# Rows and rectified rows of the expert tiles turned by 32x32 transposes on VectorE

## What was changed

For the tiles of the loop (and the last one's rows) the rows are loaded in four transfers by feature block into `zy`, with one transfer for gate and output row, and turned by one VectorE instruction that transposes 32x32 blocks. The rectified rows of each half are stored to a DRAM tensor `turning`, loaded back in another layout into `zh`, and turned by VectorE into `ht`. So that the order of features agrees, the rows of `w1` and `w2` are loaded in another order, and the transposes that stay on TensorE take strided columns. The table value of a tile's start is now read at the top of ScalarE's body.

```diff
@@ -33,6 +33,10 @@
 
 def third(i):
     return isinstance(i[0], int) and i[0] + i[1] == 2
+
+
+def fourth(i):
+    return isinstance(i[0], int) and i[0] + i[1] == 3
 
 
 def after(i, steps=1):
@@ -66,6 +70,7 @@
     assert F == 2048 and FE == 1024 and B * NS == P and B == 4 and HG * 4 * P == HG * S
 
     scratch = nc.dram_tensor("by_expert", (E * REG, ROW), F32).ap()
+    turning = nc.dram_tensor("turning", (2, 4, P, P), F32).ap()
 
 
 
@@ -244,6 +249,12 @@
         put = overlay(gh_at)
         hh_end = put("hh_end", [P, FT, P], F32R)
         hl_end = put("hl_end", [P, FT, P], F32R)
+        zy = put("zy", [P, 4, P])
+        yt = put("yt", [P, KT, P])
+        gt = put("gt", [P, 2])
+        put = overlay(qq_at)
+        zh = put("zh", [P, 2, 4, P])
+        ht = put("ht", [P, FT, P])
 
 
         def heads(j):
@@ -331,7 +342,8 @@
         begun = sem("begun")
         e0_rdy, e1_rdy, e2_rdy = sem("e0_rdy"), sem("e1_rdy"), sem("e2_rdy")
         tb_v, tab_rdy = sem("tb_v"), sem("tab_rdy")
-        in_yg = sem("in_yg")
+        in_yg, in_zy, in_gt, zy_t = sem("in_yg"), sem("in_zy"), sem("in_gt"), sem("zy_t")
+        h_out, in_zh, zh_t = [sem("h_out0"), sem("h_out1")], [sem("in_zh0"), sem("in_zh1")], [sem("zh_t0"), sem("zh_t1")]
         ty_t, yh_rdy, yl_rdy, gid_rdy = (sem(n) for n in ("ty_t", "yh_rdy", "yl_rdy", "gid_rdy"))
         p1_mm, hs_rdy, hh_rdy, hl_rdy, tr_t = (sem(n) for n in ("p1_mm", "hs_rdy", "hh_rdy", "hl_rdy", "tr_t"))
         p2_mm, o_rdy, o_out = sem("p2_mm"), sem("o_rdy"), sem("o_out")
@@ -342,8 +354,8 @@
         w_in_v = w_in.rearrange("(g j p) (m c) -> m g p j c", p=P, j=2, c=512)
         x_v = x.rearrange("b h (p u t) d -> b u p h (t d)", u=2, p=32)
         w_out_v = w_out.rearrange("(m j p) n -> m p j n", p=P, j=2)
-        w1_v = w1.rearrange("e d f -> (e d) f")
-        w2_v = w2.rearrange("e (m j p) n -> (e m) p j n", p=P, j=2)
+        w1_v = w1.rearrange("e (p k) f -> e p k f", k=KT)
+        w2_v = w2.rearrange("e (j p r s) n -> e j r p s n", j=2, r=2, s=2)
         scr_v = scratch.rearrange("(e r) c -> r e c", e=E)
 
         block = ctx.enter_context(nc.Block())
@@ -407,9 +419,9 @@
                     else:
                         sp.wait_ge(w_lo, first_block + (b + 1 - NSTAGE))
                     if b < KT:
-                        sp.dma_start(raw[:, b % NSTAGE], w1_v[bass.ds(e * DM + b * P, P), :]).then_inc(in_raw[b % NSTAGE], 16)
+                        sp.dma_start(raw[:, b % NSTAGE], w1_v[bass.ds(e, 1), :, b].rearrange("o p f -> (o p) f")).then_inc(in_raw[b % NSTAGE], 16)
                     else:
-                        sp.dma_start(raw_v[:, b % NSTAGE], w2_v[bass.ds(e * (BLK - KT) + (b - KT), 1)].rearrange("m p j n -> (m p) j n")).then_inc(in_raw[b % NSTAGE], 16)
+                        sp.dma_start(raw_v[:, b % NSTAGE], w2_v[bass.ds(e, 1), (b - KT) // 2, (b - KT) % 2].rearrange("o p s n -> (o p) s n")).then_inc(in_raw[b % NSTAGE], 16)
 
             sp.wait_ge(e0_rdy, 1)
             expert(sp.value_load(etab[0:1, E_FIRST:E_FIRST + 1], min_val=0, max_val=E - 1), 0)
@@ -759,7 +771,7 @@
                 if second(t):
                     pe.wait_ge(idx_rdy, RU[3] + 1)
                 for k in range(KT):
-                    mm = pe.transpose(PS[:, y_bank(t), k * P:k * P + P], yg[:, k * P:k * P + P], ident[:])
+                    mm = pe.transpose(PS[:, y_bank(t), k * P:k * P + P], yg[:, k:DM:KT], ident[:])
                 mm.then_inc(ty_t, 1)
 
             def place(t):
@@ -787,7 +799,7 @@
                 for j in js:
                     pe.wait_ge(hs_rdy, at(t, 2, j + 1))
                     for m in range(4):
-                        mm = pe.transpose(PS[:, 3 + j, m * P:m * P + P], hsb[:, (4 * j + m) * P:(4 * j + m + 1) * P], ident[:])
+                        mm = pe.transpose(PS[:, 3 + j, m * P:m * P + P], hsb[:, 512 * j + m:512 * j + 512:4], ident[:])
                     mm.then_inc(tr_t, 1)
 
             def PB(t, ms=range(FT), end=False, at_place=None):
@@ -795,7 +807,7 @@
                 early = first(t) or second(t)
                 if first(t):
                     pe.wait_ge(y_ea, len(UNITS))
-                pe.wait_ge(hl_rdy, at(t, 2, 1 if early and ms[-1] < 4 else 2))
+                pe.wait_ge(hl_rdy, at(t, 2, 1 if ms[-1] < 4 else 2))
                 if not early and not end:
                     pe.wait_ge(o_rdy, at(t))
                 if not first(t):
@@ -954,19 +966,16 @@
             pe.wait_ge(tab_rdy, 3)
             less4 = pe.value_load(etab[0:1, E_LESS4:E_LESS4 + 1], min_val=NT - 4, max_val=WT - 4)
             PA((0, 2))
-            TY((0, 3))
             PB(t1, (6, 7))
             with pe.Fori(0, less4) as i:
                 t = (i, 3)
                 here = place(t)
-                TR(after(t, -1))
                 PA(t, at_place=here)
                 prev = place(after(t, -1))
-                TY(after(t))
-                PB(after(t, -1), at_place=prev)
+                PB(after(t, -1), range(4), at_place=prev)
+                PB(after(t, -1), range(4, FT), at_place=prev)
             last = (less4, 3)
             here = place(last)
-            TR(after(last, -1))
             PA(last, at_place=here)
             prev = place(after(last, -1))
             PB(after(last, -1), (0, 1), at_place=prev)
@@ -1162,35 +1171,71 @@
                     act.wait_ge(scattered, 16 * 4 * ST)
                     act.wait_ge(scattered_z, 16)
                     start = act.value_load(etab[0:1, E_THIRD:E_THIRD + 1], min_val=0, max_val=E * REG - P)
-                else:
-                    act.wait_ge(ty_t, at(t))
+                act.dma_start(yg[:], scratch[bass.ds(start, P), :]).then_inc(in_yg, 16)
+
+            def start_of(t):
+                return act.value_load(tab[0:1, bass.ds(at(t, 1, T_START), 1)], min_val=0, max_val=E * REG - P)
+
+            def load_turned(t, start):
+                if not fourth(t):
+                    act.wait_ge(zy_t, at(t, 1, -3))
                     act.wait_ge(gid_rdy, at(t))
-                    start = act.value_load(tab[0:1, bass.ds(at(t, 1, T_START), 1)], min_val=0, max_val=E * REG - P)
-                act.dma_start(yg[:], scratch[bass.ds(start, P), :]).then_inc(in_yg, 16)
+                for q in range(4):
+                    act.dma_start(zy[32 * q:32 * q + 32],
+                                  scratch[bass.ds(start, P), q * P:q * P + P].rearrange("(t i) c -> i t c", i=32)).then_inc(in_zy, 16)
+                act.dma_start(gt[:], scratch[bass.ds(start, P), GATE:GATE + 2]).then_inc(in_gt, 16)
 
             def whi(base, b, slot):
                 act.wait_ge(in_raw[b % NSTAGE], base * (16 // NSTAGE) + (b // NSTAGE + 1) * 16)
                 a.activation(WH[:, bass.ds(slot + b, 1), :].rearrange("p o n -> p (o n)"), raw[:, b % NSTAGE], ACT.Copy).then_inc(w_hi, 1)
 
             def y_hi(t):
-                act.wait_ge(ty_t, at(t, 1, 1))
+                if first(t) or second(t) or third(t):
+                    act.wait_ge(ty_t, at(t, 1, 1))
+                else:
+                    act.wait_ge(zy_t, at(t, 1, -2))
                 if not first(t):
                     act.wait_ge(p1_mm, at(t, 2))
+                if not (first(t) or second(t) or third(t)):
+                    a.activation(yh[:], yt[:], ACT.Copy).then_inc(yh_rdy, 1)
+                    return
                 a.activation(yh[:], PS[:, y_bank(t), :].rearrange("p (k m) -> p k m", k=KT), ACT.Copy).then_inc(yh_rdy, 1)
 
             def relu(t, j):
                 act.wait_ge(p1_mm, at(t, 2, j + 1))
-                if not first(t):
+                if second(t) or third(t):
                     act.wait_ge(tr_t, at(t, 2))
+                elif not first(t):
+                    act.wait_ge(h_out[j], at(t, 16, -32))
                 a.activation(hsb[:, j * 512:j * 512 + 512], PS[:, j, :], ACT.Relu).then_inc(hs_rdy, 1)
 
+            def h_store(t, j):
+                act.wait_ge(hs_rdy, at(t, 2, j + 1))
+                if not third(t):
+                    act.wait_ge(in_zh[j], at(t, 16, -32))
+                act.dma_start(turning[j].rearrange("q t c -> t q c"),
+                              hsb[:, j * 512:j * 512 + 512].rearrange("t (q c) -> t q c", q=4)).then_inc(h_out[j], 16)
+
+            def h_load(t, j):
+                act.wait_ge(h_out[j], at(t, 16, -16))
+                if not third(t):
+                    act.wait_ge(zh_t[j], at(t, 1, -2))
+                act.dma_start(zh[:, j], turning[j].rearrange("q (i t) c -> (q i) t c", t=4)).then_inc(in_zh[j], 16)
+
             def h_hi(t, j, end=False):
-                act.wait_ge(tr_t, at(t, 2, j + 1))
+                if end:
+                    act.wait_ge(tr_t, 5 + j)
+                elif first(t) or second(t):
+                    act.wait_ge(tr_t, at(t, 2, j + 1))
+                else:
+                    act.wait_ge(zh_t[j], at(t, 1, -1))
                 if second(t) and j == 0:
                     act.wait_ge(pb_half, 1)
```

(45 more changed lines are left out.)

## The computation

```python
def _moe2_ref(x, expert_emb, tau, w1, w2):
    ...
    expert_idx = np.argmax(logits, axis=1)
    ...
    for e in range(E):                       # E = 8
        mask = expert_idx == e
        ...
        h = np.maximum(x[mask] @ w1[e], 0.0)         # w1[e]: 512 x 1024
        out[mask] = gate_w[mask, None] * (h @ w2[e]) # w2[e]: 1024 x 512
```

## Baseline

| what | value |
|---|---|
| time, median of 3 runs | 656.57 us (655.91 to 656.92) |
| profiled execution: time, span | 655.07 us, 653.3 us |
| busy TensorE matmul / VectorE / ScalarE | 635.2 / 439.5 / 387.9 us |
| granted TensorE clock, mean | 0.999 |
| DMA, mean over the span | 111 GB/s, 72.73 MB |

### Its profile

How to read it: one execution, slowest core, us unless ns; L and a number is a source line. 1 busy time by engine, 2 the same in 40 slices (tenths; PEclk the granted TensorE clock), 3 DMA queues, 4 the chain that set the end, 5 groups by cost and what they waited for, 6 DMA issues and landing times.

```text
span 653.3 us, 12456 instructions
## 1 busy us (share of the span) xinstructions
PE 635.2 (97%) x4182; PEld 494.6 (76%) x4183; DVE 439.5 (67%) x694; ACT 387.9 (59%) x501; POOL 59.6 (9%) x85
## 2 busy tenths in 40 slices
PE   8899989999999999999999999999999999999996
PEld 7677756777776777776678778788888888888884
DVE  6999999997888689775769668644521641271271
ACT  3889769896678786786877473443421631261260
POOL 4100000000300001100002121100100100100101
PEclk9999999999999999999999999999999999999999
DMA  9905365100534000534000822753501441163140
GB/s 271 277 2 172 121 161 194 65 2 1 155 107 129 2 1 24 173 116 143 1 1 18 288 68 92 281 194 131 207 32 49 177 149 49 48 212 126 48 161 6
DMA packets 35303, 72.73 MB, mean 111 GB/s; under 512 B 5651, under 2 KB 5651, under 8 KB 35264
## 3 DMA queue, kind: packets, MB, share of 16 engines
q1 hardware_dynamic: 27568, 56.66, 26.8%
q0 software_dynamic: 3040, 9.13, 3.6%
q10 hardware_dynamic: 4656, 6.40, 3.3%
HBM read 60.92 MB, written 12.16 MB: 112 GB/s over the span
## 4 chain that ended last, share of the span: by engine, by line
PE 55%; DVE 21%; issue 12%; ACT 6%; DMA 2%; ACTq 1%; POOL 1%; DVEq 0%; POOLq 0%
PE PS L781 17%; PE PS L810 16%; PE PS L674 9%; PE PS L619 4%; DVE qq L1560 3%; PE PS L790 2%; DVE ww L1548 2%; DVE qq L1543 2%; ACT ww L1091 2%; DVE gl L1566 2%; PE PS L571 1%; PE PS L555 1%; PE PS L762 1%; DMA yg<-by_expert 1%; DVE WL L1415 1%
## 5 line engine op out<-in xcount | busy, mean ns | idle before, releaser
L674 PE MATMUL PS<-WH,gh 128*128 128x512 f32 x256 | 103.1, 403 | 3.2 <-DVE WL L1415 1.9
L674 PE MATMUL PS<-WH,gl 128*128 128x512 f32 x256 | 100.0, 391 | 0.0
L674 PE MATMUL PS<-WL,gh 128*128 128x512 f32 x256 | 99.7, 390 | 0.0
L1193 ACT ACTIVATE hh<-PS 128x512 fp32r<-128x512 f32 x40 | 21.9, 596 | 89.4 <-PE PS L790 86.9
L1642 DVE TENSOR_TENSOR WL<-raw,WH 128x1024 f32 (+1 forms) x48 | 56.0, 1220 | 19.3 <-ACT WH L1173 19.3
L810 PE MATMUL PS<-WH,hh 128*128 (+1 forms) x160 | 64.7, 404 | 0.0
L674 PEld LDWEIGHTS PS<-WH,gh 128*128 128x128 f32 x256 | 48.0, 188 | 21.0 <-issue 8.5
L810 PE MATMUL PS<-WH,hl 128*128 (+1 forms) x160 | 62.6, 392 | 0.0
L810 PE MATMUL PS<-WL,hh 128*128 (+1 forms) x160 | 62.4, 390 | 0.0
L1173 ACT ACTIVATE WH<-raw 128x1024 f32 (+1 forms) x48 | 47.5, 1054 | 19.9 <-issue 7.5
L1661 DVE TENSOR_SCALAR osb<-PS,gid 128x512 f32<-128x512 f32 x21 | 15.7, 749 | 64.7 <-PE PS L810 64.7
(11 more groups left out here) (278 smaller groups left out, 1240.8 us busy)
## 6 DMA issues: line engine op xcount, KB each, us to landing
raw<-in_w SPq DMA_DIRECT2D x48, 512.0 KB, 4.6
raw<-in_w_in SPq DMA_DIRECT2D x36, 512.0 KB, 5.0
yg<-by_expert ACTq DMA_DIRECT2D x22, 260.0 KB, 3.6
raw<-in_w_out SPq DMA_DIRECT2D x8, 512.0 KB, 6.4
by_expert<-junk SPq DMA_DIRECT2D x1, 2080.0 KB, 9.8
wr<-in_w_in SPq DMA_DIRECT2D x4, 512.0 KB, 10.0
x_0a<-in_x SPq DMA_DIRECT2D x8, 128.0 KB, 4.5
x_1a<-in_x SPq DMA_DIRECT2D x8, 128.0 KB, 6.0
```

Source lines behind the costliest of these rows:

```text
L674: mm = pe.matmul(PS[:, 2 + t, :], a[:, v % 2, e, t * P:t * P + P], w[:, 8 + p, e * 512:e * 512 + 512], start=(p == 0 and e == 0 and i == 0 ...
L1193: a.activation(hidden(end)[0][:, 4 * j:4 * j + 4, :], PS[:, 3 + j, :].rearrange("p (k m) -> p k m", k=4), ACT.Copy).then_inc(hh_rdy, 1)
```

## Expected

TensorE bounds the loop before, ScalarE's in-order body after: 18 bodies take 249 us against 221, and of these 28 us some 7 are taken back. Forecast 678 us, range 662 to 696.

## Measured

Change in run time: +13.3%.

| kernel | time, median | ratio to before, 95% interval |
|---|---|---|
| before | 656.24 us (655.16 to 656.92, 4 runs) | 1 |
| changed | 742.97 us (741.35 to 743.70, 4 runs) | 1.1326 (1.1313 to 1.1340) |

The account below looks back on a forecast made before the run.

Parts of the forecast that it names:

- the limit of the expert loop: Expert loop: ScalarE's in-order body was expected to replace TensorE as the limit, 11.3 us for an ordinary tile against 12.27 today.
- the meeting: Loop bodies that convert weights: transfers meet the weight loads; with eight more conversions on ScalarE, about 20.5 us a body.
- its sum: Expert loop: 18 bodies, 13 x 11.3 + 5 x 20.5 = 249 us against 221 before.
- the 7 us that the prediction took back: Loop's ends and outside the loop: slack and transposes gone take back some 7 of the 28 us lost.
- its case for the other side: Loop: 2.5 us round trips, converting bodies 16 us, 13 x 10.7 + 5 x 16 = 219 us; faster by over 0.2% had 0.13.
- eight conversions: Converting bodies, five experts within the loop: eight more weight conversions in ScalarE's order, 3.90 us for four.
- 11.3 us were forecast: Ordinary loop body: ScalarE's steps of 4.6 us, some 0.7 of hops, and store and load at 3.0 us each.
- The 3.0 us from issue to landing: ScalarE's chain in the loop: store and load 3.0 us each, between the row load's 2.5 and its median of 3.6.
- 0.7 us were estimated for all hops between engines: Ordinary loop body: some 0.7 us of semaphore hops, an estimate, added to ScalarE's 4.6 us of steps.
- the 1.6 us a tile taken off TensorE: Expert loop: eight `hsb` and four `yg` transposes leave TensorE, 1.03 and 0.60 us, all on its path.
- TensorE's gain of 29 us: Expert loop: 18 tiles x 1.6 is 29 us gained, if nothing else becomes the limit.
- TensorE's 10.7 us a tile: Expert loop: a tile would take 10.7 us, against 12.27, if nothing else than TensorE becomes the limit.

## Afterwards

### Why the prediction was wrong

**Direction and limit.** The prediction said slower, as ScalarE's in-order work with a store and a load of the rectified rows would replace TensorE as the limit of the expert loop. This held. With only the rows turned on VectorE the kernel took 659.68 us, with only the rectified rows sent through DRAM 727.12 us, with both 742.97 us, against 655.59 to 656.24 us before. TensorE idles while ScalarE waits: in the changed kernel ScalarE's copy of the rows waits 72.9 us in all for the store.

**The main cause, and the step that failed.** The main cause is that the stores of rectified rows, which every tile now waits for, land late beside the bursts of weight loads. The prediction had a step for it: in a body that converts weights the transfers meet the weight loads, so about 20.5 us. That step was mis-sized: on top of an ordinary body and the conversions it left some 1.4 us for the meeting. Measured, an expert's conversions and weight loads cost 19.7 us over ordinary bodies, which in the prediction's terms makes a converting body 31.8 us, and 12.3 us of it are two stores that land late. From their issue to that of the load back it takes 7.8 and 9.1 us instead of 2.35, while the DMA engines, which also carry a burst of four 512 KB weight loads, are 0.79 to 0.96 busy. With the weight loads cut to 64 of 1024 columns this time is at most 2.93 us and the kernel took 691.85 us: 51.1 of the 86.7 us are this. The two intervals between rectifications in which the stores were late shrank by 5.5 and 6.8 us, within 0.1 us by what the stores had been late. The prediction charged the meeting to one body, while the weights come in two bursts, one at each group of four conversions, and the second burst fell into the next body's store. Its range ended at 696 us, about where the kernel without the bursts landed. In which order the DMA engines serve store and weights was not settled; with the store in pieces of 2 KB for 512 bytes the kernel still took 732.00 us.

With the measured bodies in its sum, 13 x 12.1 and 5 x 31.8 us, the loop has 316 us and not 249, and 678 becomes 745 us. That this is so near 742.97 is partly chance: the trace shows 301.1 us from the loop's first rectification to the last tile's, against 216.2 before, so 85 us more and not the sum's 95, as the loop has nine bursts and not ten and a part of the first expert's conversions lies ahead of it. Outside these two points the span grew by 1.4 us, so the 7 us that the prediction took back for the loop's ends and for transposes outside it did not show. In its case for the other side the prediction reached 653 us from a loop of 219 us, 2 us less than before; with the same 7 us taken back that sum gives about 648 us, without them 655.

**Conversions in order.** The prediction counted eight conversions, 7.8 us a converting body, in full. With the weight loads slim, shortening them too took the time from 691.85 to 666.85 us, 25 us; with the weight loads whole, from 742.97 to 723.09 us, 20 us. What was cut is two groups from 3.90 to 0.69 us in five bodies, 32 us. The rest came back as waits: the second group had filled an idle time of ScalarE, 1.47 us once it was short, before the next rectification, and with whole weight loads the two stores of an expert waited 0.6 us longer. The term was right in kind and somewhat too large.

**The ordinary body.** 11.3 us were forecast; it took 12.0 to 12.3. The 3.0 us from issue to landing, for store and load each, on top of the issue, was too much: store issue to load issue is 2.35 us, load issue to transpose 2.74. Too little stood for the rest: a strided transpose takes 1.12 us and not the 0.71 us of a contiguous one, twice in the chain; five DMA issues for rows hold up a copy by 0.8 us; and 1.26 us pass between a body's last copy and the next rectification, where 0.7 us were estimated for all hops between engines. The errors nearly cancel, but they decide that the 1.6 us a tile taken off TensorE bring nothing: an ordinary body takes as long as the 12.27 us before. That is why the kernel with slim loads and short conversions, at 666.85 us, is still not faster than before. In that run the same ordinary pace came back, 12.0 to 12.3 us, next to short bodies.

Put together, and in this order: 742.97 us less 51.1 (weight traffic) less 25.0 (conversions) is 666.85 us, 11 above before; in the other order it is 19.9 for the conversions and 56.2 for the traffic. What is left is TensorE's gain of 29 us lost and 11 more. Against TensorE's 10.7 us a tile the ordinary body's 12.1 us lose 25 us over 18 bodies, and some 3 us an expert, the shortened conversions and a longer idle time before them, lose 15.

**TensorE's clock.** In the first burst TensorE ran out of work at 554.35 us; the granted clock was still 1.00 in the window from 554 us, 0.96 in that from 556, and 0.50, which is 1.2 GHz, from 558 to 564 us. The mean duration of a matmul of the high parts in the product with `w1` rose from 401 to 456 ns over the run. This is a consequence more than a cause. After the second burst (product from 587.16 to about 595.1, at the lower level in its first half) ScalarE stood idle for 1.26 us before its first rectification, the same as in an ordinary body, and 0.1 us longer than usual before its second. With the weight loads slim the mean clock of the run was 0.972 instead of 0.939 and the ordinary bodies kept their length.

### What to carry to other kernels

Before work is taken off the busiest engine by a detour through DRAM, write down the serial chain of the detour in the order of the engine that waits for it, with all issues, and compare it with the time of an iteration, and not the engine's busy sum: here ScalarE was 59% busy before and 53% after. A landing that joins the chain must be priced at the worst traffic of the loop: a prefetch that was harmless while nobody waited (DMA 0.98 busy, TensorE full) cost 5.5 and 6.8 us a burst once somebody did. If such a trip is needed, one could put the wait for it on an engine that has nothing else in its order, and the bulk loads in small portions or another place; neither was tried here.

### What the runs showed of the hardware

- A store of 256 KB took 2.3 us from issue to landing where no bulk loads ran; beside four 512 KB loads from another engine's queue it took up to 9.2 us. Cut into 2 KB pieces, not 512 bytes, it was a little faster in both cases (store issue to load issue 2.1 against 2.35, and 6.0 and 6.9 against 7.8 and 9.1 us). In the changed kernel, from 400 to 720 us, ScalarE's queue, with pieces of 512 bytes and 2 KB, took 27.1% of the DMA engines' time for 24.15 MB, the weights' queue 19.9% for 20.97 MB. The Trainium skill, "DMA: Bandwidth & Descriptors", section "Issuing engines are not separate DMA queues", has DMAs issued by several engines run on the same DMA engines, so that issuing from more of them saves only the issue time; the trace agrees, with a store on ScalarE's queue delayed by loads on SyncE's.
- A 32x32 stream transpose of 128x512 took 1.12 us when it read and wrote with steps of four floats, 1.09 us when only its reads had these steps, and 0.71 us contiguously; bytes and shape are the same. The Trainium skill, "SBUF — State Buffer", section "Door 1: The DMA port swizzle (why `[64,N]` ≈ `[32,N]`)", tells of 16-byte lines in this memory, with a penalty for each access that crosses to a new line. Steps of four floats are 16 bytes, so each element here lies in a new line, and 1.12 against 0.71 us fits that. The same note counts a stride of four fp32 as free, and with this the measurement does not agree: at that stride the transpose took 0.38 to 0.41 us longer. That the line is the reason was not isolated.
